# Lone attention and its hand-overs to the two-layer network put into another order

## What was changed

- The transposes of a tile's last 128 keys leave `transpose_tile` for `transpose_end`, with a semaphore of their own. In the lone attention the first tile's is done after the second tile's main transposes. The wait for the earlier head's `end_lo` moves with it.
- The lone attention's copies and sums of the value products come one head later or at its next first tile; scaling, widening and splitting move by a tile.
- The value loads are issued between the two placements of a pair instead of behind the loads of queries and keys; the values' cast comes at the second tile.
- The first three weight blocks are cast on VectorE, and GpSimd splits them before it rotates the keys of pair 5. GpSimd starts on pair 1 only when VectorE's first low queries are done.
- A chunk's last head has its tiles at j = 0, 2, 4, 6, so that it is transposed, and its value products made, inside that head's eight units; two units instead of three are then begun with their first three tiles at the start of a later chunk.

The diff, cut to its core:

```diff
+        def tile_at(i, j):
+            if i % H == H - 1:
+                return {0: -1, 2: 0, 4: 1, 6: 2}.get(j)
+            return {0: -1 if i % H else None, 3: 0, 5: 1}.get(j)
...
                 load_unit(n)
             for p in range(4):
                 place(p + 1, 0)
+                load_values(p + 1)
                 place(p + 1, 1)
                 load_queries(p + 3)
                 load_keys(p + 3)
-                load_values(p + 1)
...
             def weight_lo(n):
                 slot = n % RING
-                pool.wait_ge(w_hi_done, n + 1)
+                if n < AHEAD:
+                    pool.wait_ge(first_w_hi, n + 1)
+                else:
+                    pool.wait_ge(w_hi_done, n - AHEAD + 1)
...
-            pool.wait_ge(sin_in, 16)
+
+            pool.wait_ge(first_q_lo, 1)
...
                 keys_lo(p + 2)
-            for par in range(2):
-                pool.wait_ge(scored, QN * (7 + par))
-                nc.gpsimd.memset(q_one[par][:, PADS].bitcast(F32), 0.0).then_inc(pads_zero, 1)
-                nc.gpsimd.memset(q_two[par][:, PADS].bitcast(F32), 0.0).then_inc(pads_zero, 1)
+            values_lo(3)
+            rope_queries(5)
             for n in range(AHEAD):
                 weight_lo(n)
+            rope_keys(5)
             for n in range(ALL_UNITS):
                 i, j = H + n // 8, n % 8
                 p = i // 2
                 r = p + 2
                 if n + AHEAD < ALL_UNITS:
                     weight_lo(n + AHEAD)
+                if n < 2:
+                    pool.wait_ge(scored, QN * (7 + n))
+                    nc.gpsimd.memset(q_one[n][:, PADS].bitcast(F32), 0.0).then_inc(pads_zero, 1)
+                    nc.gpsimd.memset(q_two[n][:, PADS].bitcast(F32), 0.0).then_inc(pads_zero, 1)
+                if n == 2:
+                    queries_lo(5)
+                    keys_lo(5)
...
                 act.wait_ge(max_done, n + 1)
                 if n >= 3:
-                    act.wait_ge(transposed, n - 2)
+                    act.wait_ge(end_transposed, n - 2)
...
             def end_hi(i):
+                act.wait_ge(end_transposed, QN * i + QN)
                 nc.scalar.copy(pt_end[buffer_of(i)][D:P, :], banks[D:P, END_BANK, 0:CT]).then_inc(end_hi_done, 1)
...
-                if t == 2 and i:
-                    copy_out_lo(i - 1)
+                if t == 0 and i >= 2:
+                    copy_out_lo(i - 2)
...
                 if i % 2 == 0:
-                    if t == 0:
+                    if t == 1:
                         values_hi(p)
-                    if t == 1 and p:
+                    if t == 2 and p:
                         widen_sums(p - 1)
                 else:
-                    if t == 0:
+                    if t == 0 and p < 3:
                         queries_hi(p + 2)
-                    if t == 1 and p:
+                    if t == 2 and p:
                         output_hi(p - 1)
-                    if t == 2:
+                    if t == 2 and p < 3:
                         keys_hi(p + 2)
-                if i == H - 1:
-                    weight_hi(t)
+            probs_hi(H * QN - 1)
+            end_hi(H - 1)
+            copy_out_lo(H - 2)
...
+                tile = tile_at(i, j) if beside else None
                 evict_a(n - 1)
-                if j == 0 and i <= ITERS:
-                    probs_hi(QN * i - 1)
-                    end_hi(i - 1)
-                if beside and j == 3:
-                    probs_hi(QN * i)
-                if beside and j == 5:
-                    probs_hi(QN * i + 1)
+                if tile is not None:
+                    probs_hi(QN * i + tile)
+                    if tile in (-1, 2):
+                        end_hi(i - 1 if tile < 0 else i)
...
+                if n == 0:
+                    exp_tile(H * QN)
+                if tile is not None and QN * i + tile + 1 < STEPS:
+                    exp_tile(QN * i + tile + 1)
+                if i % H == 0 and i <= ITERS and j == 0:
+                    if n == 0:
+                        widen_sums(p - 1)
+                        copy_out_lo(i - 1)
                     output_hi(p - 1)
                 if not beside:
                     continue
+                if n in (1, 2):
+                    (queries_hi if n == 1 else keys_hi)(5)
                 if j == 2 and not first:
-                    if i % 2 == 0:
-                        widen_sums(p - 1)
                     copy_out_lo(i - 1)
+                if i % H == H - 1 and j == 7:
+                    widen_sums(p)
+                    copy_out_lo(i)
                 if i % 2 == 0:
-                    if j == 4 and p < 8:
-                        values_hi(p)
+                    if j == 4:
...
+            def first_weight_hi(n):
+                dve.wait_ge(w_in[n], 16)
+                nc.vector.tensor_copy(w_st[HI][:, n, :], w_raw[:, n, :]).then_inc(first_w_hi, 1)
...
-                if t == 0 and i % 2 == 0 and p:
-                    invert_sums(p - 1)
                 if n:
                     probs_lo(n - 1)
                 if t == 0 and i:
                     end_lo(i - 1)
-                    if i % 2 and p:
+                if t == 0 and i >= 2:
+                    add_outputs(i - 2)
+                if i % 2 == 0:
+                    if t == 1 and p:
+                        invert_sums(p - 1)
+                else:
+                    if t == 1 and p:
                         scale_outputs(p - 1)
-                if t == 2 and i:
-                    add_outputs(i - 1)
-                    if i % 2 and p:
+                    if t == 2 and p:
                         output_lo(p - 1)
+                if n in (11, 13, 15):
+                    first_weight_hi((n - 11) // 2)
+            probs_lo(H * QN - 1)
+            end_lo(H - 1)
+            invert_sums(H // 2 - 1)
+            add_outputs(H - 2)
...
+                if tile is not None:
+                    probs_lo(QN * i + tile)
+                    if tile in (-1, 2):
+                        end_lo(i - 1 if tile < 0 else i)
+                    if QN * i + tile + 1 < STEPS:
+                        max_tile(QN * i + tile + 1)
+                if i % H == 0 and i <= ITERS and j == 0:
+                    if n == 0:
+                        add_outputs(i - 1)
+                    scale_outputs(p - 1)
+                    output_lo(p - 1)
+                evict_b(n - 1)
+                if not beside:
+                    continue
+                if i % H == H - 1:
+                    if j == 6:
+                        invert_sums(p)
+                    if j == 7:
+                        add_outputs(i)
+                if not first:
+                    if i % 2 == 0 and j == 1:
                         invert_sums(p - 1)
-                    probs_lo(QN * i - 1)
-                    end_lo(i - 1)
...
-                if t == 0 and i:
-                    pe.wait_ge(end_lo_done, i)
...
-                nc.tensor.transpose(banks[:, END_BANK, t * P:(t + 1) * P], prob[:, n % 3, S - P:S], ident[:, :])
                 for m in range(4):
                     last = nc.tensor.transpose(probs_t(n)[:, m, :], prob[:, n % 3, m * P:(m + 1) * P], ident[:, :])
                 last.then_inc(transposed, 1)
+
+            def transpose_end(n):
+                i, t = n // QN, n % QN
+                if t == 0 and i:
+                    pe.wait_ge(end_lo_done, i)
+                nc.tensor.transpose(banks[:, END_BANK, t * P:(t + 1) * P], prob[:, n % 3, S - P:S], ident[:, :]) \
+                    .then_inc(end_transposed, 1)
...
-                if t == 0 and i % 2 and i > 2:
+                if t == 1:
+                    transpose_end(n - 1)
+                if t >= 1:
+                    transpose_end(n)
+                if t == 1 and i % 2 and i > 2:
                     spread_sums(i // 2 - 1)
-                if t == 1 and i:
+                if t == 1 + i % 2 and i:
                     value_products(i - 1)
             for c in range(CHUNKS):
                 start, ahead = UNITS * c, H * (c + 1)
-                if c:
-                    transpose_tile(QN * ahead - 1)
-                    if ahead < ITERS:
-                        score_tile(QN * ahead)
-                hidden_unit(start, range(KT - 1))
-                value_products(ahead - 1)
-                hidden_unit(start + 1, range(KT - 1))
-                spread_sums(ahead // 2 - 1)
-                hidden_unit(start + 2, range(KT - 1))
-                for u in range(3):
+                hidden_unit(start, range(1))
+                if c == 0:
+                    hidden_unit(start, range(1, KT - 1))
+                    value_products(ahead - 1)
+                    hidden_unit(start + 1, range(KT - 1))
+                    spread_sums(ahead // 2 - 1)
+                    hidden_unit(start + 2, range(KT - 1))
+                else:
+                    spread_sums(ahead // 2 - 1)
```

(92 more changed lines are left out.)

## The program it belongs to

```python
def _attn_ref(q, k, v):            # rotate() is the rotary embedding
    scores = scale * np.matmul(rotate(q), rotate(k).transpose(0, 1, 3, 2))
    scores = scores - np.max(scores, axis=-1, keepdims=True)
    attn = np.exp(scores)
    attn = attn / (np.sum(attn, axis=-1, keepdims=True) + 1e-09)
    return np.matmul(attn, v)

x = attn_out.transpose(0, 2, 1, 3).reshape(B * S, H * D)
h = x @ moe_w_in;   x = (h * (1.0 / (1.0 + np.exp(-h)))) @ moe_w_out
h = x @ moe2_w_in;  y = np.where(h > 0, h, np.exp(np.minimum(h, 0)) - 1) @ moe2_w_out
```

## Baseline

| | before |
|---|---|
| time, median of three | 605.18 us |
| profiled execution, its own time / its span | 603.25 / 601.5 us |
| mean granted TensorE clock | 0.977 |
| busy PE, PEld | 551.0 us (92%), 538.0 us (89%) |
| busy DVE, ACT, POOL | 293.4 (49%), 353.9 (59%), 347.2 us (58%) |
| mean DMA rate | 128 GB/s |

### Profiler output for the unedited kernel

One profiled execution on the slowest core, in us unless ns is written; L12 is line 12 of the kernel. 1 busy time (PEld: TensorE's weight loads), 2 busy tenths in 40 slices (PEclk: granted clock), 3 DMA queues, 4 the chain that ended last, 5 costly groups with the idle time before them and its releaser, 6 DMA issues.

```text
span 601.5 us, 9270 instructions
## 1 busy us (share of the span) xinstructions
PE 551.0 (92%) x3308; PEld 538.0 (89%) x3308; DVE 293.4 (49%) x502; ACT 353.9 (59%) x729; POOL 347.2 (58%) x284
## 2 busy tenths in 40 slices
PE   0775767999999999999999999999999899999998
PEld 0664766999999999999999999999999899999997
DVE  5556644665333788322666333788322551037600
ACT  1567654877554777545778454777454773346531
POOL 6575664786775565564465465445443666656662
PEclk9979877999999999999999999999999999999999
DMA  6555335254555354445344434344333344434451
GB/s 231 181 160 166 91 97 178 87 162 135 166 139 148 108 149 111 161 121 162 87 126 119 120 108 124 88 110 125 104 126 103 105 124 134 125 110 124 123 151 42
DMA packets 43229, 77.16 MB, mean 128 GB/s; under 512 B 5296, under 2 KB 12848, under 8 KB 43184
## 3 DMA queue, kind: packets, MB, share of 16 engines
q1 hardware_dynamic: 41456, 74.21, 42.5%
q10 hardware_dynamic: 1728, 2.36, 1.1%
HBM read 63.57 MB, written 2.36 MB: 110 GB/s over the span
## 4 chain that ended last, share of the span: by engine, by line
PE 77%; DVE 9%; ACT 4%; DMA 3%; issue 3%; POOL 2%; SPq 1%; ACTq 0%; DVEq 0%; POOLq 0%
PE banks L855 60%; PE banks L820 6%; PE banks L799 4%; PE banks L782 3%; PE banks L784 3%; DMA v_raw<-v 2%; DVE banks L660 1%; DVE act_buf L658 1%; ACT prob L417 1%; DVE g_lo L666 1%; DVE neg_max L590 1%; PE banks L797 1%; DMA k_st<-k_raw 1%; DVE pt_lo L597 1%; DMA k_raw<-k 1%
## 5 line engine op out<-in xcount | busy, mean ns | idle before, releaser
L310 POOL TENSOR_TENSOR w_lo<-w_raw,w_hi 128x512 fp32r<-128x512 f32 x192 | 247.5, 1290 | 210.3 <-ACT w_hi L456 210.2
L456 ACT CAST w_hi<-w_raw 128x512 fp32r<-128x512 f32 x192 | 119.3, 621 | 53.2 <-PE banks L855 49.5
L855 PE MATMUL banks<-x_lo,w_hi 128*128 128x384 f32 x384 | 131.5, 342 | 6.8 <-POOL w_lo L310 5.9
L855 PE MATMUL banks<-x_hi,w_lo 128*128 128x384 f32 x384 | 129.3, 337 | 0.0
L855 PE MATMUL banks<-x_hi,w_hi 128*128 128x384 f32 x384 | 129.1, 336 | 0.0
L855 PE MATMUL banks<-g_lo,w_hi 128*128 128x384 f32 x384 | 128.9, 336 | 0.0
L855 PE MATMUL banks<-g_hi,w_lo 128*128 128x384 f32 x384 | 128.5, 335 | 0.0
L855 PE MATMUL banks<-g_hi,w_hi 128*128 128x384 f32 x384 | 128.4, 334 | 0.0
L590 DVE TENSOR_REDUCE neg_max<-banks 128x1 f32<-128x576 f32 x72 | 54.3, 754 | 105.4 <-PE banks L784 105.1
L855 PEld LDWEIGHTS banks<-x_lo,w_hi 128*128 128x128 f32 x384 | 72.5, 189 | 10.8 <-POOL w_lo L310 5.2
L782 PE MATMUL banks<-k_st,q_one 128*128 128x288 f32 x160 | 54.0, 352 | 29.0 <-DVE q_two L644 15.0
(11 more groups left out here) (73 smaller groups left out, 745.1 us busy)
## 6 DMA issues: line engine op xcount, KB each, us to landing
w_raw<-w SPq DMA_DIRECT2D x192, 256.0 KB, 2.7
q_raw<-q SPq DMA_DIRECT2D x11, 384.0 KB, 3.1
q_one<-q_raw SPq DMA_DIRECT2D x44, 96.0 KB, 2.6
k_raw<-k SPq DMA_DIRECT2D x7, 576.0 KB, 4.2
k_st<-k_raw SPq DMA_DIRECT2D x28, 144.0 KB, 2.7
v_raw<-v SPq DMA_DIRECT2D x8, 320.0 KB, 4.6
out<-act_buf ACTq DMA_DIRECT2D x12, 192.0 KB, 2.5
q_two<-q_raw SPq DMA_DIRECT2D x22, 96.0 KB, 2.5
```

Of the source, the lines that this page charges most:

```text
L310: nc.gpsimd.tensor_tensor(w_st[LO][:, slot, :], w_raw[:, slot, :], w_st[HI][:, slot, :].bitcast(F32), ALU.subtract).then_inc(w_lo_done, 1)
L456: nc.scalar.copy(w_st[HI][:, slot, :], w_raw[:, slot, :]).then_inc(w_hi_done, 1)
L855: last = nc.tensor.matmul(dst, w_st[wp][:, slot, m * P:(m + 1) * P], src[xp][:, tile, :], start=start and n == 0, stop=stop and n == 2)
```

## Expected

TensorE was taken to bound most of the kernel, 97 to 277 us, leaving gains in lone attention and hand-overs: 6 + 2.5 + 2.5 - 1.5 + 2.5 = 12 us, so 605.2 - 12 = 593.2 us; range 587 to 599 us.

## On the chip

Run time went down by 3.6%.

The changed kernel takes 583.47 us, median of four (582.3 to 584.99), against 605.35 us before: 21.9 us less. The ratio is 0.9641, with a 95% interval of 0.9596 to 0.9686. The forecast was 593 us in 587 to 599 us, so the direction held and the size did not.

A forecast was written before the change was run, and what follows sets the result against it.

The forecast's parts named there:

- The values: Lone attention: ScalarE's two waits for the values' transfer, 6.2 us, shrink with earlier load and later cast; 6 us gained.
- Outputs and last keys: Lone attention: separate signal frees main transposes from 4.6 and 3.4 us waits; with later output copy, 2.5 us gained.
- The first weights: TensorE's first unit waited 4.3 us for GpSimd's low weight part; splitting weights before last keys' rotation gains 2.5 us.
- What was given back: GpSimd's later second-pair rotation, three weight casts on VectorE, every head still passing ScalarE: 1.5 us lost.
- The later hand-overs: Between chunks TensorE idled 1.2 and 2.3 us; finishing the last head inside the chunk before gains 2.5 of 3.5 us.
- The slow side: Late placements hold scores some 3 us, four times; crowded last-head tiles stall units: 609 us; chance of slower 0.03.

## Afterwards

### Why the prediction was right about the direction and wrong about the size

The main cause of the 21.9 us is two chains of waits in the stretch where attention runs alone, each of which comes round once for a pair of heads: one through the values' transfer (10.6 us) and one through the outputs' copy and the low last keys (8.2 us). Each of them was cut by the change in two places at once. Both prices are losses of the changed kernel when that part was put back.

**The values.** The prediction took back 6 us, the wait of ScalarE for the transfer as the trace shows it. With the values' load and cast both put back as they were the changed kernel took 594.1 us instead of 583.5 us: 10.6 us. In the kernel before this part alone gained 8.9 us. Either half of it is nearly enough: with the load's order alone put back it took 585.5 us, with the cast's place alone 583.1 us. In the chain of work that ended last of the kernel before, one turn runs from the release of a placement at 46.99 us to the next at 66.77 us, through the keys' placement, the values' load, the cast, the exponential and the value products (start and length in us):

```profile
46.99 0.02 SPq L201
...
49.46 2.46 DMA k_st<-k_raw
...
52.85 4.88 DMA v_raw<-v
...
58.50 0.84 ACT prob L417 x2
...
61.78 2.56 PE banks L820 x8
...
66.77 0.02 SPq L201
```

So the values' load waited for a placement that itself waited for the tiles behind the load before. The mechanism was right and the term too small, for two reasons. Each wait stood ahead of an exponential, so TensorE stood still for longer than ScalarE did (5.4 us against 3.5 us in the kernel with the part put back; in the kernel before TensorE was busy for 1.97 us of the 6 us from 54 us on). And after the gap TensorE's granted clock was 0.50, that is 1.2 GHz instead of 2.4 GHz: in the kernel before, the four windows of 3 us at 57, 60, 77 and 80 us have 0.57, 0.50, 0.65 and 0.50.

```profile
57.00:60.00 3.00, 0.61 (x2) 0.62 (x3) 0.16 (x1) 2.22 (x5) 1.45 (x1) 0.57 0.64 163
60.00:63.00 3.00, 3.00 (x13) 2.98 (x13) 1.85 (x3) 1.54 (x4) 2.92 (x4) 0.50 0.00 0
```

The columns are TensorE's matmuls, its weight loads, VectorE, ScalarE and GpSimd, then the clock, the DMA share and GB/s. From 60 to 63 us TensorE is busy all the time and does only 13 matmuls; with the gap filled, a window of 3 us right behind it held 27. Thirty unused transposes put into each of two such gaps kept the clock at 1.00 and made the kernel 3.9 us faster (590.2 us against 594.1 us), with no wait shortened. The Trainium skill, page "TensorE: Matmul & The Clock Gate", section "What's actually happening", says that the default state is throttled and that activity releases it, at 1.2 and 2.4 GHz; the trace agrees, with 0.50 after the gaps and 1.00 with the gaps filled. The prediction had no term for the clock, although the page before shows it at 7 and 8 tenths in the lone attention. Over the whole stretch up to the first unit's low part the same 347 matmuls were busy for 66.3 us before and 57.4 us after.

**Outputs and last keys.** The prediction counted 2.5 us for the separate signal of the last keys and the later copy of the outputs together, because "most of this lies beside the wait for the exponentials". This is the step that failed most: the term was 2.5 us and 8.2 us were measured. With the outputs put back alone the kernel took 583.0 us, with the transposes joined again alone 585.3 us, and with both 591.7 us: 8.2 us together. The waits do not lie beside others, they follow each other in one chain from a head's value products over the copy, the addition, the maximum and the low last keys to the next head's first transposes. Each wait is cheap when the chain is cut elsewhere and dear when it is whole. In the kernel before it was whole: it runs from 81.77 to 88.31 us. TensorE's clock fell with these waits as well (0.80 and 0.72 in two windows of 6 us where the changed kernel has 1.00); its share of the 8.2 us is open.

**The first weights.** 2.5 us were expected from GpSimd splitting the weights ahead of the last keys. With this put back the kernel took 584.4 us, 0.9 us more, which its runs do not tell from nothing. The hand-over was 3.6 us shorter with it, but head 8 started 1.3 us later.

**What was given back.** The prediction took off 1.5 us for GpSimd's later start on the second pair and VectorE's casts. No harm of the later start is seen: the first maximum starts at 13.92 us instead of 16.29 us. VectorE's steps on the first queries take 0.55, 0.56 and 0.55 us instead of 1.35, 1.23 and 1.64 us, and GpSimd stands still beside them; GpSimd begins 3.6 us later (12.52 us instead of 8.92 us). By the third head 0.9 us of this is left. That part was not run by itself.

**The later hand-overs.** 2.5 us expected of 3.5 us idle. TensorE's idle time there is wholly gone, but from the first unit's low part to the end the trace gains 1.7 us. In the long stretches ahead of and between the two hand-overs TensorE's idle time rose from 1.4 us to 3.9 us, with waits for exponentials (1.7 us) and for a widened sum (1.0 us) that were not there before. Not all that was won at the hand-overs stayed won.

**The slow side.** Late placements were named as the way to a slower time. They are there once: TensorE waits 6.1 us for the second pair's keys, whose transfer takes 6.4 us (24.7 to 31.1 us). It is not repeated four times, and the third head starts no later than before (32.56 us against 33.46 us).

The sum of what was measured, 10.6 + 8.2 + 0.9 + 1.7 = 21.4 us, comes near to the 21.9 us. That it closes so well is in part luck: with the ratios within each batch instead of the medians the same terms are 12.3 + 9.3 + 3.1 + 1.7 = 26.4 us. The groups were each put back alone, so the sum shows only that the overlap between them is not large.

### What to carry to other kernels

A wait's length in the trace is not its price. Follow the chain it is in: if several waits follow each other in a chain that comes round again and again, putting one of them back may cost nothing while the chain is cut elsewhere, and putting parts back one by one undercounts them (here 0 and 1.9 us singly, 8.2 us together; 2.0 and 0 us singly, 10.6 us together). So try the suspects in pairs too. And where TensorE stands still for some microseconds ahead of work that others wait for, look at the granted clock behind the gap and add that time to the wait's price.

### What the runs showed of the hardware

With the values' load and cast put back, TensorE's granted clock fell to 0.50 after gaps of 5.4 and 4.0 us in which it did nothing, and stayed at 1.00 when thirty 128x128 transposes took 3.5 and 3.4 us of them. At 0.50 the same eight value products took 2.56 us on the chain before the change (at 61.78 and 81.77 us) and 1.39 us at 1.00 (at 43.17 us). So doing useless work in a gap made the kernel faster by 3.9 us.

Two of VectorE's rotation steps on 128x384 took 1.35 and 1.23 us while GpSimd rotated the second pair, and 0.55 and 0.56 us when GpSimd had been told to wait. No run changed this wait alone. The lines of the kernel before and then of the kernel after, from their timelines (start and length in us):

```profile
9.07 1.35 DVE L697 TENSOR_TENSOR q_raw<-q_raw,table 128x384 f32<-128x384 f32 x1
10.45 1.23 DVE L700 TENSOR_TENSOR q_raw<-q_raw 128x384 f32<-128x384 f32 x1
```

```profile
9.64 0.55 DVE L723 TENSOR_TENSOR q_raw<-q_raw,table 128x384 f32<-128x384 f32 x1
10.22 0.56 DVE L726 TENSOR_TENSOR q_raw<-q_raw 128x384 f32<-128x384 f32 x1
```
